# An earlier fourth gated value, two splits in a pause of VectorE, and a later table load, in an attention and feed-forward kernel

**Trace summary.** One profiled execution on the slowest core, in us unless ns is written; L12 is line 12 of the kernel. 1 busy time (PEld: TensorE's weight loads), 2 busy tenths in 40 slices (PEclk: granted clock), 3 DMA queues, 4 the chain that ended last, 5 costly groups with the idle time before them and its releaser, 6 DMA issues.

```text
span 1169.3 us, 20841 instructions
## 1 busy us (share of the span) xinstructions
PE 1150.3 (98%) x7962; PEld 946.3 (81%) x7962; DVE 923.9 (79%) x1419; ACT 750.6 (64%) x1224; POOL 122.6 (10%) x150
## 2 busy tenths in 40 slices
PE   7899999999999999999999999999999999999998
PEld 6778888778888877888888888888888888888887
DVE  5775676786667678667767898988988988988987
ACT  3565555555555555555556787877877867867875
POOL 2033222003323100332200000000000000000000
PEclk9999999999999999999999999999999999999999
DMA  7512321662132175322137200200200200200000
GB/s 259 163 45 73 134 81 60 206 196 96 58 134 82 59 219 201 117 73 91 63 95 274 72 1 1 73 1 1 73 0 0 72 0 0 72 0 0 37 1 36
DMA packets 40720, 94.05 MB, mean 80 GB/s; under 512 B 4288, under 2 KB 4288, under 8 KB 40640
## 3 DMA queue, kind: packets, MB, share of 16 engines
q1 hardware_dynamic: 40640, 92.95, 23.9%
HBM read 80.35 MB, written 12.58 MB: 79 GB/s over the span
## 4 chain that ended last, share of the span: by engine, by line
PE 94%; DVE 3%; ACT 1%; DMA 1%; issue 1%; SPq 0%; ACTq 0%; DVEq 0%
PE ps_h L1243 9%; PE ps_h L1245 9%; PE ps_h L1250 9%; PE ps_h L1398 7%; PE ps_h L1399 7%; PE ps_h L1403 7%; PE ps_y L1436 7%; PE ps_y L1442 7%; PE ps_y L1438 7%; PE ps_y L1322 5%; PE ps_y L1327 5%; PE ps_y L1323 4%; PE ps_h L1225 2%; PE ps_h L1201 1%; PE ps_y L1311 1%; PE ps_h L1211 1%
## 5 line engine op out<-in xcount | busy, mean ns | idle before, releaser
L1243 PE MATMUL ps_h<-xop,wop 128*128 128x512 f32 x484 | 189.4, 391 | 2.7 <-ACT probs_t L507 2.0
L1245 PE MATMUL ps_h<-xop,wop 128*128 128x512 f32 x484 | 189.0, 391 | 0.0
L1250 PE MATMUL ps_h<-xop,wop 128*128 128x512 f32 x484 | 149.5, 390 | 0.0
L1398 PE MATMUL ps_h<-x_split,weights 128*128 128x512 f32 x384 | 149.4, 389 | 0.0
L1399 PE MATMUL ps_h<-x_split,weights 128*128 128x512 f32 x384 | 149.4, 389 | 0.0
L1436 PE MATMUL ps_y<-weights,hid 128*128 128x512 f32 x360 | 140.0, 389 | 0.0
L1438 PE MATMUL ps_y<-weights,hid 128*128 128x512 f32 x360 | 140.0, 389 | 0.0
L871 DVE TENSOR_TENSOR wop<-rawp,wop 128x448 fp32r<-128x448 f32 x144 | 89.0, 647 | 39.6 <-ACT wop L494 39.6
L750 ACT ACTIVATE tmp<-ps_h 128x512 f32<-128x512 f32 x96 | 57.1, 595 | 92.5 <-PE ps_h L1403 92.5
L892 DVE TENSOR_TENSOR x_raw<-ps_h,probs_t 128x512 f32<-128x512 f32 x70 | 48.1, 686 | 81.8 <-PE ps_h L1250 81.5
L1243 PEld LDWEIGHTS ps_h<-xop,wop 128*128 128x128 f32 x484 | 91.2, 188 | 23.1 <-issue 2.4
(11 more groups left out here) (103 smaller groups left out, 2280.9 us busy)
## 6 DMA issues: line engine op xcount, KB each, us to landing
rawp<-wgv_l SPq DMA_DIRECT2D x36, 512.0 KB, 3.8
oraw<-wo_l SPq DMA_DIRECT2D x72, 256.0 KB, 4.0
unit<-v_l SPq DMA_DIRECT2D x24, 512.0 KB, 5.1
unit<-k_l SPq DMA_DIRECT2D x24, 368.0 KB, 4.1
unit<-q_l SPq DMA_DIRECT2D x24, 256.0 KB, 3.3
x_stage<-y_dram SPq DMA_DIRECT2D x6, 1024.0 KB, 5.8
out<-stage SPq DMA_DIRECT2D x24, 256.0 KB, 2.3
braw<-wb_l SPq DMA_DIRECT2D x11, 512.0 KB, 6.1
```

What stands on the lines that cost most here:

```text
L1243: nc.tensor.matmul(dst, w_h[k], xop[:, m, 0, k, :], start=first and k == 0, stop=False, skip_group_check=True)
L1245: nc.tensor.matmul(dst, w_l[k], xop[:, m, 0, k, :], start=False, stop=False, skip_group_check=True)
L1250: last = nc.tensor.matmul(dst, w_h[k], xop[:, m, 1, k, :], start=False, stop=k == 1, skip_group_check=True)
L1398: nc.tensor.matmul(dst, lhs(c, 0), x_split[:, 0, c, :], start=(c == 0), stop=False)
```

**Old kernel.**

| | before |
|---|---|
| device time, median of 3 | 1173.45 us |
| profiled execution: its time, its span | 1171.25 us, 1169.3 us |
| TensorE busy | 1150.3 us, 98% |
| VectorE, ScalarE busy | 923.9 us (79%), 750.6 us (64%) |
| the chain that ended last: TensorE, VectorE, ScalarE, DMA | 94%, 3%, 1%, 1% |
| mean granted TensorE clock | 0.997 |
| the table load ahead of the sigmoids, first half | 1.28 us, from 61.48 us |

**Computes.**

```python
# 1. attention of 4 x 8 heads over 768 tokens of 64 numbers, in chunks of 32 queries:
#    each sees 16 keys to its left, its own 32, 8 to its right, and 8 memory keys
# 2. two feed-forward stages on x (3072 tokens x 512)
gate = 1.0 / (1.0 + np.exp(-(x @ w_gate)))          # 512 x 1536
val = x @ w_val                                     # 512 x 1536
x = gate * val @ w_out                              # 1536 x 512
h = x @ w_in                                        # 512 x 2048
P = a[0] + a[1] * h + a[2] * h**2 + a[3] * h**3
Q = 1.0 + np.abs(b[0]) * np.abs(h) + np.abs(b[1]) * h**2
out = (P / (Q + 1e-06)) @ w_out2                    # 2048 x 512
```

**Change tried.** ScalarE loads the table of the sigmoid behind the third snapshot of the gates' chain, where it loaded it ahead of it (in the first quad of each half). In VectorE's first quad alone (the branch `else` of `if u:`), the first split of the next weights and the split of a piece of `w_out` come ahead of the values' second chain sum, the second split of the weights comes directly behind that sum, and the fourth `value` stands directly behind the third, ahead of two splits of the weights and the first two `split_hid`.

```diff
                     split_x(s, T3, 1)
                     snapshot(cg, 1)
                     split_x(s, T4, 1)
+                    snapshot(cg, 2)
                     nc.scalar.preload_act_table_set("sigmoid_and_others")
-                    snapshot(cg, 2)
                     split_wout(n + 2)
                     gate(u, 0)
...
                     chain_sum(cv, 2)
                     value(u, 2)
                 else:
+                    split_w(cg + 2, 0)
+                    split_wout(n + 3)
                     chain_sum(cv, 1)
-                    split_w(cg + 2, 0)
+                    split_w(cg + 2, 1)
                     value(u, 1)
                     chain_sum(cv, 2)
-                    split_w(cg + 2, 1)
                     value(u, 2)
-                    split_wout(n + 3)
-                    split_hid(u, 0)
+                    value(u, 3)
                     split_w(cg + 2, 2)
                     split_w(cg + 2, 3)
+                    split_hid(u, 0)
                 split_hid(u, 1)
-                value(u, 3)
+                if u:
+                    value(u, 3)
                 split_hid(u, 2)
```

**Estimate beforehand.** TensorE, 98% busy, was taken to bound the kernel, gaining only where it stands still in the first quad: 2.2 + 1.7 + 0.8 = 4.7 us, of 1173.45 us, giving 1168.8 us, range 1167.2 to 1171.2 us.

**Effect.** New time over old: 0.9961, so close to no change.

The kernel after the change takes 1169.10 us (median of 8 executions, 1168.54 to 1170.99), the kernel before takes 1174.07 us beside it (8 executions, 1171.16 to 1179.07). The ratio is 0.9961, 95% interval 0.9945 to 0.9977: 4.6 us less, between 2.7 and 6.5 us. Each ratio in this document is estimated over all the executions of both kernels, with its interval, and is not the quotient of the two medians (here 0.9958). One of the 30 executions of the kernel before that were timed beside the experiments took 2318.25 us, and the ratios leave it out as a slow one. The profiled executions are 2.5 us of span apart (1169.3 and 1166.8 us).

The account below looks back on a forecast made before the run.

Parts of the forecast that it names:

- The main cause: Before M6 of the second quad: the fourth gated value directly behind the third starts some 2.9 us sooner, covering the 2.19 us gap.
- The term of the clock: Behind M6's gap in the second quad: granted clock 0.58 for 4.10 us; 1.7 us more gained if it stays up.
- a clock that falls anyway: Likeliest weaker outcome: the clock falls in any case or a short gap stays, near 1170.5 us.
- The term of the table load: Small gap in the first quad: third snapshot ahead of the load gives 0.67 us and about 0.1 us of slower start.
- The splits in the pause: VectorE's splits moved in front fill a pause and wait for ScalarE's halves, ready by then; no gain of their own counted.
- The way to the other side: Second half: the load delays the first gate up to 1.28 us, clock 0.58 for 4 us; ends near 1175 us.

**Why the prediction was right, and what it had too large.**

**The main cause holds.** The forecast was 1168.8 us within 1167.2 to 1171.2 us; the kernel takes 1169.1 us, and 0.9961 (0.9945 to 0.9977) of the time before. The gain comes from the place of the fourth gated value in VectorE's list. It started 3.48 us behind the third, with five splits between; ScalarE's last split, its snapshot and so the product M6 of the second quad waited for it, and TensorE stood still for 2.02 us. Directly behind the third it starts 0.60 us behind it, the wait is gone, and the same matmul comes 2.18 us sooner. The prediction had 2.19 us. With the value moved alone the gap is closed too, and that matmul comes 2.18 us sooner in its trace (ratio 0.9982, 0.9963 to 1.0000).

**The term of the clock: right in size, wrong in being certain.** The sum counted 1.7 us for a clock that stays up once the gap is gone. Where the kernel before was profiled, that is what it was worth: 1.69 us between the two traces, and 1.53 us when the gap was filled with nine useless matmuls and nothing else gained. But the gap does not always bring the fall. With the table load moved alone the gap was 2.03 us and the clock stayed at 1.00 behind it; of twelve gaps of 2.10 us that a wait for useless sums of GpSimd made in other quads, three were followed by the half clock. The term should have been 1.7 us times a chance, and the sum a range from about 2.2 us, without the fall, to 3.9 us, with it. The prediction named a clock that falls anyway as a weaker outcome; the case that it had not fallen in the first place, in part of the executions, was missing.

The clock has the same two levels in all these traces. The starts of 128x512 matmuls were 0.43 us apart at 0.50 and 0.23 us apart at 1.00, that is at 1.2 and 2.4 GHz. The Trainium skill, page "TensorE: Matmul & The Clock Gate", section "Wait — 56ns, not 53.3ns?", gives 426.7 ns and 215.7 ns for the steps of back-to-back matmuls of this width. The first agrees with the trace (0.427 us). At full speed the step is 0.227 us here, where every matmul has a weight load of its own, and the measurement decides.

**The term of the table load: this step failed.** The prediction said that the third snapshot ahead of the 1.28 us table load "gives 0.67 us and about 0.1 us of slower start", 0.8 us. The snapshot did end sooner and M3 started 0.94 us sooner, but the next product, M4, waits for a chain sum of VectorE that stands behind three splits of the last tokens' operands, and there TensorE now stands for 0.55 us. What is left is 0.06 us. With the table load moved alone the trace shows the same, 0.95 us gained at M3 and 0.83 lost at M4. The timings agree, though they could not tell 0.8 us by themselves: the table load moved alone gave a ratio of 1.0003 (0.9990 to 1.0016), and the whole change with the table load put back 0.9962 (0.9943 to 0.9980), against 0.9961 with it moved. The prediction looked at the wait that ended last in front of M3, and not at the one just behind it. In the trace before, VectorE's sum ended at about 64.6 us for an M4 that started at 64.91 us, 0.3 us of slack under a gain of 0.8. VectorE and TensorE before the change:

```profile
63.93 0.69 DVE L892 TENSOR_TENSOR x_raw<-ps_y,probs 128x512 f32<-128x512 f32 x1
```
```profile
64.91 0.39 PE L1243 MATMUL ps_y<-xop,wop 128*128 128x512 f32 x1
```

**The splits in the pause.** The prediction gave them no term. In the traces they had one, of about 0.6 us, as a loss avoided: with the value moved and the splits left behind it, VectorE came 1.2 us later to the first chain sum of the second quad, ScalarE's gate and snapshot followed it, and TensorE lost 0.62 us in front of later products.

**The way to the other side**, by which the kernel would have become slower, was that the later table load would delay the first gate where a later part of the tokens begins. There TensorE has no wait for ScalarE in the trace after the change. Its waits behind 90 us add up to 2.0 us, all of them short, for attention's probabilities, a copy out of PSUM, a split of `w_out` and its own issue; before they were 1.5 us.

**What stays open.** The terms that the traces show add up to 2.2 to 3.9 us; the timing says 4.6 us, between 2.7 and 6.5. The upper end of the terms lies inside that, the lower end just outside, so either the fall was frequent in the timed executions before, or chance has added something. The executions were not profiled one by one at this gap, but each has its mean granted clock. It is 0.9941 on average over the 46 on record of the two kernels that keep the gap (the kernel before, and the table load moved alone), and 0.9956 over 36 of the four that close or fill it, with one of 0.943 left out. One fall, 3.4 us at 0.50, takes 0.0015 off such a mean, so this speaks for a fall in most executions. It does not show it, as the clock also varies in the first 55 us, and executions of the kernel before spread from 0.990 to 0.999 and from 1170.3 to 1180.5 us. That the forecast met 1169.1 us so closely is partly luck: 0.75 us too much for the table load, and the full clock term.

The Trainium skill, page "ScalarE: Activation LUTs", section "What ACT_TABLE_LOAD costs", gives 1283 ns for the load and about 1380 ns more for a drain. The load took 1.28 us here, as it says. The instruction behind it started 0.01 us after its end, and the load 0.02 us behind the one ahead of it, before the change and after. So no run here shows the drain, and a sum with 2.66 us for the load would have been wrong. ScalarE after the change:

```profile
62.28 0.60 ACT L507 ACTIVATE probs<-ps_h 128x512 f32<-128x512 f32 x1
62.90 1.28 ACT L560 ACT_TABLE_LOAD   x1
64.19 0.63 ACT L501 ACTIVATE wout<-oraw 128x512 fp32r<-128x512 f32 x1
```

**What to carry to other kernels.**

When one engine's ordered list feeds another's first wait, move the instruction that others wait for ahead of those that nobody needs yet, and then use the engine's pause for the backlog, or the next wait takes part of the gain. Before booking a gap as gain, look at what the very next instruction waits for and how much slack it has. Book the full gap, but the clock's fall behind a gap of about 2 us only with a chance, unless several executions show it there each time.

**What the runs showed of the hardware that was not expected.**

TensorE's clock fell to half behind some gaps of 2.0 to 2.1 us and not behind others of the same length at the same place in the work: in one of two traces with the gap that the kernel before has by itself, and behind 3 of 12 made ones. Of gaps of 3.2 to 4.8 us 14 of 16 brought it, of the four of 2.7 to 3.0 us two, and none of those under 2 us behind 55 us in any trace here; the longest of these were 1.15, 1.45 and 1.87 us. Why one gap of 2 us brings it and the next does not stays open here. Where it fell behind 2 us, 4.10 us of work were done at 0.58, which cost 1.5 to 1.7 us; behind half of the gaps above 3 us that brought it, the stretch at half clock was about twice as long and cost 2.7 to 2.9 us. In the trace with nine matmuls in the gap, whose result nobody reads, it stayed up.

Most of VectorE's splits were longer beside GpSimd's sums. Of the 72 splits of `w_out` in the trace before, the 57 with GpSimd idle took 0.68 to 0.69 us, and 14 of the 15 beside its sums 0.99 to 1.23 us; a split reads both its operands from SBUF. The 30 chain sums that lay wholly beside GpSimd's sums, with one operand in PSUM, took 0.67 to 0.69 us as all others did. After the change a split of `w_out` in the pause took 1.22 us, with GpSimd busy from 68.2 to 72.3 us; with the value alone moved the same split came at 74.20 us, with GpSimd idle, and took 0.68 us. VectorE's timeline of the two kernels, in this order:

```profile
69.77 1.22 DVE L876 TENSOR_TENSOR wout<-oraw,wout 128x512 fp32r<-128x512 f32 x1
```
```profile
74.20 0.68 DVE L876 TENSOR_TENSOR wout<-oraw,wout 128x512 fp32r<-128x512 f32 x1
```
